# Attention and two MLPs on one core: later keys and queries transposed by VectorE instead of TensorE

## The diff under test

Keys and queries of jobs 4 to 15 are loaded as 32x32 squares (128 bytes per row of a square), so placed that a transpose of each square by VectorE gives the layout that the scores need, and the loading waits on VectorE's semaphore. TensorE's transposes and ScalarE's copies of them are gone for these jobs; the block maxima are taken from SBUF. KQ of a job stands two steps before the end of the job ahead of it, its scores behind the value products of that job. The value products of jobs from 5 on go to hidden bank 0. `load_keys(6)` stands before `load_w(0, 6)`, and the kept sums of values have a place of their own.

```diff
-    SLOTS = {(0, 0): [KQ], (0, 2): [KX], (1, 1): [SC, NM], (2, 1): [TR], (3, 0): [PV]}
-
-    SOON = {(0, 2): [KQ], (2, 0): [SC], (2, 2): [NM], (3, 0): [TR], (3, 2): [PV]}
-
+    SLOTS = {(0, 0): [(NM, 0)], (1, 0): [(TR, 0)], (2, 2): [(KQ, 1)], (3, 0): [(PV, 0), (SC, 1)]}
+
+    SOON = {(0, 2): [(KQ, 0)], (2, 0): [(SC, 0)], (2, 2): [(NM, 0)], (3, 0): [(TR, 0)], (3, 2): [(PV, 0)],
+            (4, 0): [(KQ, 0)], (5, 0): [(SC, 0)], (5, 2): [(NM, 0)], (6, 0): [(TR, 0)],
+            (6, 2): [(KQ, 1)], (7, 0): [(PV, 0), (SC, 1)]}
...
-    k_raw = place("k_raw", [P, 4, 2, D])
-    kx_raw = place("kx_raw", [P, 4, 2, D])
-    vsum0 = kx_raw[KW:KU]
-    q_raw = place("q_raw", [P, QTILES, 2, D])
+    k_raw = place("k_raw", [P, KB + QB, SQ])
+    q_raw = place("q_raw", [P, QB, SQ])
...
+        def values_bank(j):
+
+            return banks(j)[0] if j <= NPAIR else hid[0]
+
+        def values_step(j):
+
+            return (chunk(j) - 1) * FT + FT // NPAIR * pair(j) + 3
...
+            def load_squares(dst, src, token, squares, loaded, rows=SQ):
+
+                for h in range(2):
+                    for d in range(D // SQ):
+                        p0, flat = h * D + d * SQ, src[h]
+                        rows_of = bass.AP(flat.tensor, flat.offset + token * D + d * SQ,
+                                          [[D, rows], [SQ * D, squares], [1, SQ]])
+                        sp.dma_start(dst[p0:p0 + rows, 0:squares, :], rows_of).then_inc(loaded, 16)
 
             def load_keys(j):
-                b, hs, n = batch(j), heads(pair(j)), KROWS[half(j)]
-                s0 = 0 if half(j) == 0 else CH - WINDOW
+                b, hs = batch(j), heads(pair(j))
                 if j > NPAIR:
-                    sp.wait_ge(pe_k, j)
-                load_pair(k_raw, n, k[b, hs, s0:s0 + 4 * n, :], k_loaded)
-                if j > NPAIR:
-                    sp.wait_ge(pe_q, j)
-                load_pair(q_raw, P, q[b, hs, half(j) * CH:half(j) * CH + CH, :], q_loaded)
+                    sp.wait_ge(dve_ks, j)
+                load_squares(q_raw, q[b, hs], half(j) * CH, QB, q_loaded)
                 if half(j) == 0:
-                    if kx_jobs(j) > NPAIR + 1:
-                        sp.wait_ge(pe_kx, kx_jobs(j) - 1)
-                    load_pair(kx_raw, KXROWS, k[b, hs, 4 * KROWS[0]:S, :], kx_loaded)
-
-
+                    load_squares(k_raw, k[b, hs], -WINDOW, KB, k_loaded)
+                    load_squares(k_raw[:, KB:KB + QB, :], k[b, hs], CH, QB, k_loaded)
+                elif j < JOBS - 1:
+                    load_squares(k_raw, k[b, hs], CH - WINDOW, KB, k_loaded)
+                else:
+                    load_squares(k_raw, k[b, hs], CH - WINDOW, KB - 1, k_loaded)
+                    load_squares(k_raw[:, KB - 1:KB, :], k[b, hs], S - WINDOW, 1, k_loaded, rows=WINDOW)
...
-                if stage == KQ:
+                if stage == KQ and j < NPAIR:
                     act.wait_ge(pe_k, j + 1)
                     if j >= 2:
                         act.wait_ge(pe_s, j - 1)
@@ -562,12 +581,8 @@
                         src = bass.AP(flat.tensor, flat.offset + first, [list(flat.ap[0]), [QT, nu], [1, width]])
                         return copy(kt[:, s, u0:u0 + nu, col:col + width], src)
 
-                    if half(j) == 0:
-                        windows(0, 1, WINDOW, 0, KW - WINDOW)
-                        windows(1, UNITS - 1, 0, QT - WINDOW, KW).then_inc(act_k, 1)
-                    else:
-                        windows(0, UNITS - 1, 0, 0, KW)
-                        windows(UNITS - 1, 1, 0, (UNITS - 1) * QT, KW - WINDOW).then_inc(act_k, 1)
+                    windows(0, 1, WINDOW, 0, KW - WINDOW)
+                    windows(1, UNITS - 1, 0, QT - WINDOW, KW).then_inc(act_k, 1)
                     act.wait_ge(pe_q, j + 1)
                     copy(qt[:, s, :], bk[1][:, 0:CH]).then_inc(act_q, 1)
                 elif stage == SC:
@@ -592,7 +607,7 @@
                     act.wait_ge(pe_v, j + 1)
                     if c >= 2:
                         act.wait_ge(pe_h, (c - 1) * FT)
-                    copy(x_hi[:, c % 2, p, :], bk[0][:, 0:CH]).then_inc(act_x, 1)
+                    copy(x_hi[:, c % 2, p, :], values_bank(j)[:, 0:CH]).then_inc(act_x, 1)
...
+                elif stage == KQ:
+
+                    dve.wait_ge(pe_s, j - 1)
+                    dve.wait_ge(q_loaded, 64 * (j - NPAIR + 1))
+                    dve.transpose(qt[:, s, :], q_raw[:, :, :].rearrange("p b c -> p (b c)"))
+                    dve.wait_ge(k_loaded, 16 * key_loads(j))
+                    flat = k_raw[:, 0, 0:1]
+                    src = bass.AP(flat.tensor, flat.offset, [list(flat.ap[0]), [QT, UNITS], [1, KW]])
+                    dve.transpose(kt[:, s, :, 0:KW], src).then_inc(dve_kt, 1)
+                    if half(j) == 0:
+                        other = g_neg[:, :]
+                        dve.wait_ge(dve_h, values_step(j - 1))
+                        dve.transpose(other, k_raw[:, KB:KB + QB, :].rearrange("p b c -> p (b c)")).then_inc(dve_kt, 1)
+                        dve.wait_ge(dve_kt, j - NPAIR + late(j))
+                        dve.tensor_reduce(maxima[:, 0:QB].rearrange("p (u b) -> p u b", b=QT // BLOCK),
+                                          kt[:, s, :, WINDOW:WINDOW + QT].rearrange("p u (b r) -> p u b r", r=BLOCK),
+                                          AX.X, ALU.max).then_inc(dve_max, 1)
+                        dve.wait_ge(dve_kt, j - NPAIR + late(j) + 1)
+                        dve.tensor_reduce(maxima[:, QB:NB], other.rearrange("p (b r) -> p b r", r=BLOCK),
+                                          AX.X, ALU.max).then_inc(dve_max, 1)
+                        dve.wait_ge(dve_max, 2 * late(j))
+                    else:
+                        dve.wait_ge(dve_ks, j)
+                    summaries_to_windows().then_inc(dve_ks, 1)
...
                 before = j - 1 if j > NPAIR else 0
-                if stage == KQ:
+                if stage == KQ and first:
                     if j == 0:
                         pe.wait_ge(pool_ready, 1)
+                    pe.wait_ge(k0_loaded[p], 16)
+                    transposes(bk[0], k_raw0, KROWS, 4).then_inc(pe_k, 1)
+                    pe.wait_ge(q0_loaded[p], 16)
+                    if j == 3:
+                        pe.wait_ge(act_su, 1)
+                    transposes(bk[1], q_raw0, P, QTILES).then_inc(pe_q, 1)
+                elif stage == KX:
+                    pe.wait_ge(dve_kmax, j + 1)
+                    pe.wait_ge(kx0_loaded[p], 16)
+                    transposes(bk[0], kx_raw0, KXROWS, 4).then_inc(pe_kx, 1)
+                elif stage == SC:
                     if first:
-                        pe.wait_ge(k0_loaded[p], 16)
+                        pe.wait_ge(act_k, j + 1)
+                        pe.wait_ge(act_q, j + 1)
                     else:
-                        pe.wait_ge(dve_x, before + 1)
-                        pe.wait_ge(k_loaded, 32 * (j - NPAIR + 1))
-                    transposes(bk[0], k_raw, k_raw0, n, 4).then_inc(pe_k, 1)
-                    if first:
-                        pe.wait_ge(q0_loaded[p], 16)
-                        if j == 3:
-                            pe.wait_ge(act_su, 1)
-                    else:
+                        if j <= NPAIR + 1:
+                            pe.wait_ge(dve_x, before + 1)
                         pe.wait_ge(act_pt, 2 * before + 2)
-                        pe.wait_ge(q_loaded, 32 * (j - NPAIR + 1))
-                    transposes(bk[1], q_raw, q_raw0, P, QTILES).then_inc(pe_q, 1)
-                elif stage == KX and half(j) == 0:
-                    pe.wait_ge(dve_kmax, kx_jobs(j))
-                    if first:
-                        pe.wait_ge(kx0_loaded[p], 16)
-                    else:
-                        pe.wait_ge(kx_loaded, 32 * (kx_jobs(j) - NPAIR))
-                    transposes(bk[0], kx_raw, kx_raw0, KXROWS, 4).then_inc(pe_kx, 1)
-                elif stage == SC:
-                    pe.wait_ge(act_k, j + 1)
-                    pe.wait_ge(act_q, j + 1)
                     pe.wait_ge(dve_ks, j + 1)
                     for u in range(UNITS):
                         for h in range(2):
...
                         pe.wait_ge(act_su, j + 1)
                     else:
                         pe.wait_ge(v_loaded[s], 96 * ((j - NPAIR) // 2 + 1))
+                        if j > NPAIR:
+                            pe.wait_ge(dve_g, values_step(j))
                     pe.wait_ge(act_pt, 2 * (j + 1))
                     for u in range(UNITS):
                         for h in range(2):
                             rows, tokens = slice(h * QT, (h + 1) * QT), slice((u % 2) * QT, (u % 2 + 1) * QT)
                             values = vw0[0:KU, u, 2 * p + h, :] if first else vw[0:KU, s, u, h, :]
-                            last = pe.matmul(bk[0][rows, u * QT:(u + 1) * QT], values, pt[0:KU, s, h * UP + u // 2, tokens],
```

(104 more changed lines are left out.)

## The computation

```python
def _attn_ref(q, k, v):            # (2, 8, 768, 64) each
    B, H, S, D = q.shape
    block, window = (32, 16)
    nb, pos = S // block, np.arange(S)
    scale = 1.0 / np.sqrt(D)
    k_sum = k.reshape(B, H, nb, block, D).max(axis=3)
    v_sum = v.reshape(B, H, nb, block, D).mean(axis=3)
    scores_l = scale * np.matmul(q, k.transpose(0, 1, 3, 2))
    mask_l = np.abs(pos[:, None] - pos[None, :]) < window
    scores_s = scale * np.einsum('bhsd,bhnd->bhsn', q, k_sum) + np.log(block)
    scores_l_m = np.where(mask_l, scores_l, -1000000000.0)
    a = softmax(np.concatenate([scores_l_m, scores_s], axis=-1))
    return np.matmul(a, np.concatenate([v, v_sum], axis=2))

# x: attention as (1536 tokens, 512)
h = x @ w_in1;  g = np.maximum(h, 0) + alpha * np.minimum(h, 0);  x = g @ w_out1     # 512 -> 2048 -> 512
h = x @ w_in2;  g = P(h) / (Q(h) + 1e-6);                         out = g @ w_out2   # cubic over quadratic
```

## Where the time went without the edit

| | us |
|---|---|
| median of 3 runs | 621.68 |
| lowest and highest | 620.59, 622.9 |
| span of the profiled execution | 619.2 |
| TensorE busy | 610.2 (99%) |
| VectorE busy | 414.0 (67%) |
| ScalarE busy | 311.4 (50%) |
| GpSimd busy | 197.3 (32%) |

### Profiler output for the unedited kernel

How to read it: one execution, slowest core, us unless ns; L and a number is a source line. 1 busy time by engine, 2 the same in 40 slices (tenths; PEclk the granted TensorE clock), 3 DMA queues, 4 the chain that set the end, 5 groups by cost and what they waited for, 6 DMA issues and landing times.

```text
span 619.2 us, 10885 instructions
## 1 busy us (share of the span) xinstructions
PE 610.2 (99%) x4059; PEld 569.6 (92%) x4059; DVE 414.0 (67%) x953; ACT 311.4 (50%) x778; POOL 197.3 (32%) x221
## 2 busy tenths in 40 slices
PE   8899999999999999999999999999999999999997
PEld 7699999999999999999999899899899999989996
DVE  3865456555654555455555699778978788778875
ACT  3974544423332433232333586656755765656564
POOL 5564659000000000000333375434434433433431
PEclk9989999999999999999999999999999999999999
DMA  8999606320222022002344300001000000001001
GB/s 209 217 261 270 150 2 133 68 46 18 64 51 48 4 51 51 2 1 77 101 129 136 103 1 1 1 1 52 1 1 1 35 17 1 0 2 52 0 2 51
DMA packets 72724, 37.31 MB, mean 60 GB/s; under 512 B 47120, under 2 KB 66080, under 8 KB 72480
## 3 DMA queue, kind: packets, MB, share of 16 engines
q1 hardware_dynamic: 72672, 36.63, 23.0%
HBM read 32.58 MB, written 3.15 MB: 58 GB/s over the span
## 4 chain that ended last, share of the span: by engine, by line
PE 96%; DVE 3%; ACT 0%; issue 0%; POOL 0%; POOLq 0%
PE acc L960 15%; PE acc L962 14%; PE acc L961 14%; PE hid L960 11%; PE hid L962 11%; PE hid L961 11%; PE att L960 4%; PE att L962 4%; PE att L961 4%; PE att L950 2%; PE att L922 2%; PE att L886 2%; PE att L929 1%; PE att L883 1%; PE acc L1047 1%; DVE probs L774 1%
## 5 line engine op out<-in xcount | busy, mean ns | idle before, releaser
L960 PE MATMUL hid<-x_hi,w_in_hi 128*128 128x384 f32 x384 | 130.4, 340 | 0.0
L962 PE MATMUL hid<-x_hi,w_in_lo 128*128 128x384 f32 x384 | 129.3, 337 | 0.0
L961 PE MATMUL hid<-x_lo,w_in_hi 128*128 128x384 f32 x384 | 129.2, 336 | 0.0
L517 POOL TENSOR_TENSOR w_out_lo<-w_out_raw,w_out_hi 128x512 fp32r<-128x512 f32 x32 | 41.3, 1295 | 219.4 <-ACT w_out_hi L548 218.7
L960 PE MATMUL acc<-g_hi,w_out_hi 128*128 128x384 f32 x256 | 91.0, 356 | 0.0
L538 POOL TENSOR_SCALAR qpart<-habs,ab 128x384 f32<-128x384 f32 x64 | 44.0, 688 | 142.9 <-ACT poly L696 142.2
L962 PE MATMUL acc<-g_hi,w_out_lo 128*128 128x384 f32 x256 | 86.8, 339 | 0.0
L961 PE MATMUL acc<-g_lo,w_out_hi 128*128 128x384 f32 x256 | 86.5, 338 | 0.0
L548 ACT ACTIVATE g_hi<-hid 128x384 fp32r<-128x384 f32 x96 | 48.3, 503 | 67.8 <-PE acc L962 61.1
L794 DVE TENSOR_TENSOR g_lo<-hid,g_hi 128x384 fp32r<-128x384 f32 x64 | 35.6, 556 | 64.2 <-ACT g_hi L548 64.2
L962 PE MATMUL acc<-w_out_hi,g_lo 128*128 128x512 f32 x192 | 76.1, 396 | 0.0
(11 more groups left out here) (163 smaller groups left out, 1155.5 us busy)
## 6 DMA issues: line engine op xcount, KB each, us to landing
w_in_raw<-in_moe_w_in_dram SPq DMA_DIRECT2D x32, 256.0 KB, 4.4
w_out_raw<-in_moe_w_out_dram SPq DMA_DIRECT2D x16, 512.0 KB, 4.0
vw<-in_v_dram SPq DMA_DIRECT2D x32, 120.0 KB, 5.6
out_dram<-out_sb SPq DMA_DIRECT2D x12, 256.0 KB, 2.0
q_raw<-in_q_dram SPq DMA_DIRECT2D x24, 96.0 KB, 2.8
k_raw<-in_k_dram SPq DMA_DIRECT2D x16, 100.0 KB
vs_raw<-in_v_dram SPq DMA_DIRECT2D x2, 768.0 KB, 7.3
k_raw<-in_k_dram SPq DMA_DIRECT2D x4, 208.0 KB
```

Of the source, the lines that this page charges most:

```text
L517: pool.tensor_tensor(w_out_lo[:, f, :], w_out_raw[:, f, :], w_out_hi[f][:, :].bitcast(F32), ALU.subtract).then_inc(pool_w_out, 1)
L960: pe.matmul(dst, lhs[0], rhs[0], start=start, stop=False)
L961: pe.matmul(dst, lhs[0], rhs[1], start=False, stop=False)
L962: return pe.matmul(dst, lhs[1], rhs[0], start=False, stop=stop)
```

## Forecast, written ahead of the run

The prediction took TensorE to bound the kernel, busy 70.00 of 70.00 us between 175 and 245 us. Sum: 621.7 - 9.7 - 1.5 + 2 = 612.5 us, range 609 to 617.

## Measured

The kernel needs nearly the same time, 0.5% more.

The kernel got slower: 623.85 us median of 16 runs (620.41 to 627.09), against 620.85 us of 16 runs of the kernel before (619.73 to 622.9); the ratio is 1.005, 95% interval 1.0034 to 1.0066. The profiled execution takes 620.7 us from first to last instruction, 619.2 us before.

The account below looks back on a forecast made before the run.

Parts of the forecast that it names:

- should land in time: Loads of keys and queries: squares double the packets, but DMA engines are at a fifth, with 17 us between jobs.
- The way to the other side that I named: 128-byte pieces land late, VectorE stands still, TensorE waits 1.2 us per job: about 625 us; slower by over 0.5%: 0.04.
- The transposes leave TensorE's stream: Jobs 4 to 15: twelve jobs save 0.70 us each, four save 0.335 us more, 9.7 us in all.
- Value products and scores side by side: TensorE saves one change between large and small products per job: 12 x 0.12 us, about 1.5 us.
- VectorE's work in first-half jobs: Transposing passes, about 3.2 us, ahead of the low part value products await: 0.5 us for each of four jobs, 2 us.

Follow-up runs that it names:

- the two kernels that avoid it at job 8: On the new loading order (616.12 us): job 8's maxima copy made a reduction, 612.19 us; or copy kept and GpSimd's second sum started after it, 612.76 us.

## Afterwards

### Why the prediction was wrong

I forecast 612.5 us, from 621.7; it came out at 623.85 us and slower than before.

The main cause: VectorE now asks for the keys of job 8 two steps before chunk 2 begins, and the loading queue could not give them then. In that queue they stand behind a block of values that waits for GpSimd's first sum, done at 98.7 us. VectorE stood 5.5 and 3.1 us for the two loads, with the low part that TensorE wanted behind them in its program; TensorE stopped for 9.2 us, and then ran at a granted clock of 0.56 for 5 us, 1.9 us more. These 11.1 us outweigh the gain, which is 9.2 us up to the last job in the profile. That makes the kernel 1.9 us slower there; the medians differ by 3.0 us, and the 1.1 us between are open. Shown: with job 8's keys and job 7's values moved ahead of the waiting entry the kernel took 616.1 us, 0.990 of the time before; with the keys alone moved 615.6 us; with GpSimd's sum made sooner and no load moved 615.5 us; with the values alone 621.6 us, and the stop still 6.8 us. (The kernel before took 620.6 to 621.0 us beside these.)

The step that failed is the sentence that the squares "should land in time". It judged by how busy the DMA engines are, a fifth, and by the 17 us between jobs. Both are averages over the steady part. The load was late by its place in an in-order queue, at the one spot where the queue waits on another engine, and by a deadline that the change had moved forward. The kernel before could have told it: its queue stood idle until 96.65 us at the same entry, and job 8's last keys were issued at 104.9 us, 2 us after VectorE asks for them now. The way to the other side that I named had the right chain (VectorE stands for keys, TensorE for VectorE) at nearly the right time, 625 us, but with the wrong cause: small pieces landing late at every job. In the kernel after, VectorE's waits for keys and queries at all other jobs together come to 0.4 us. At job 8 the small loads did lengthen the wait, 7.4 us of issuing instead of 4.1; with the queue free that cost nothing. I gave that way 4 in 100.

The terms of the sum held, but for the second, which was too small:
- The transposes leave TensorE's stream: I had 0.70 us for each of twelve jobs and 0.335 us for each of four, 9.7 us. With them gone and the scores kept apart from the value products, the step between undisturbed jobs of second halves is 19.48 us instead of 20.21, 0.73 us less.
- Value products and scores side by side: I had 0.12 us a job, 1.5 us. Measured 0.21 us a job in the step (19.27 against 19.48 us), not 0.12; the kernels with and without it took 611.8 and 614.1 us, with intervals that overlap.
- VectorE's work in first-half jobs: I had 0.5 us each, 2 us. Measured 0.38 us of standing and steps 0.46 us longer (19.73 against 19.27 us), 1.8 us; it went when the work was put one step sooner.

Two terms were missing beside the main one. The copy of the maxima can collide with GpSimd's additions (2.37 instead of 0.23 us), which the late keys hid in the changed kernel and which came out when they were loaded in time: 616.1 us with it, 612.2 and 612.8 us in the two kernels that avoid it at job 8. The stop there falls from 2.5 to about 0.4 us in them, which is 2.1 of these 3 to 4 us; the rest is open. And the eight small loads of job 4 take 4.4 us of issuing instead of 2.3 us, ahead of output weights that ScalarE waits for: a stop of 1.1 to 2.9 us at 39 us. How much of the time's spread in the changed kernel (620.4 to 627.1 us) comes from that is open.

With the loads reordered, the copy made a reduction, the output weights of the start ahead of job 4's keys, and VectorE's work put one step sooner from job 8 on, the kernel takes 608.9 us, 0.980 of the time before: the forecast gain was there, and was lost to a wait.

### What to carry to other kernels

When a change asks for data sooner, look up the entry that loads it, and every entry ahead of it in its queue, with the time at which each was issued before: where a queue stands idle in front of an entry that waits on another engine, nothing behind that entry can come sooner. A stage moved to an in-order engine holds back whatever stands behind it there, so put work that waits for loads where nothing urgent follows. Mending one wait can bring a second one into the open; read the profile again before the sum is closed.

### What the runs showed of the hardware

- A VectorE copy from SBUF to SBUF of 144 columns took 0.19 to 0.23 us alone and 2.37 us when it began 0.06 us behind a GpSimd addition of 1024 columns; two other kernels show it at 2.31 and 2.36 us, 0.14 and 0.10 us behind. In the changed kernel one began 0.37 us into a GpSimd subtraction of 1.30 us and took 1.02 us. Each ended within 0.1 us of GpSimd's instruction. A reduction writing the same values took 0.30 us beside the addition. VectorE's 32x32 transposes (0.57 us for 384 columns, 0.74 for 576) ran beside GpSimd's subtractions of the weights, 1.3 us each, at their usual length.
- In a stop of 9.2 us TensorE's granted clock was 0.50 in the last 5 us of it, and 0.56 in the 5 us behind it. Around a stop of 2.5 us it stayed at 1.00 in two profiles and fell to 0.79 and 0.87 in a third, where the next step took 21.2 instead of 19.7 us. A stop of 2.9 us was followed by 5 us at 1.00 in one profile and at 0.66 in another, so the length of a stop alone did not tell what it cost. The price was up to 1.9 us above its length.
